# Two more key tiles of the softmax denominator are added on VectorE before the ones products

**Trace summary.** One profiled execution on the slowest core, in us unless ns is written; L12 is line 12 of the kernel. 1 busy time (PEld: TensorE's weight loads), 2 busy tenths in 40 slices (PEclk: granted clock), 3 DMA queues, 4 the chain that ended last, 5 costly groups with the idle time before them and its releaser, 6 DMA issues. The chain is left out here.

```text
span 1191.5 us, 21543 instructions
## 1 busy us (share of the span) xinstructions
PE 1152.7 (97%) x6731; PEld 1021.9 (86%) x6732; DVE 490.9 (41%) x1057; ACT 458.8 (39%) x845; POOL 535.1 (45%) x526
## 2 busy tenths in 40 slices
PE   5999999999999999999999979999999999999995
PEld 4878787799999999999999868888888888888874
DVE  6767676553453444445456452111111111111720
ACT  4666766543434343343433222223222222322221
POOL 6767777590020020201056368800635799703712
PEclk9999999999999999999999999999999999999998
DMA  5665555400010010100024365111515555114964
GB/s 145 180 176 165 145 139 142 154 1 1 1 54 1 0 53 0 53 0 27 27 71 132 134 208 176 39 49 35 185 44 185 185 184 186 35 44 136 349 187 71
DMA packets 84663, 122.14 MB, mean 103 GB/s; under 512 B 33408, under 2 KB 33408, under 8 KB 84608
## 3 DMA queue, kind: packets, MB, share of 16 engines
q1 hardware_dynamic: 65344, 78.35, 21.2%
q0 software_dynamic: 7168, 21.05, 5.9%
q10 hardware_dynamic: 12096, 22.03, 5.6%
HBM read 87.68 MB, written 33.72 MB: 102 GB/s over the span
## 5 line engine op out<-in xcount | busy, mean ns | idle before, releaser
L537 POOL TENSOR_TENSOR W<-raw,W 128x512 fp32r<-128x512 f32 x160 | 212.9, 1330 | 13.4
L535 POOL TENSOR_SCALAR W<-raw 128x512 fp32r<-128x512 f32 x160 | 101.7, 635 | 172.3 <-DMA raw<-w_all 170.9
L1071 DVE TENSOR_TENSOR hT_lo<-ps,hT_hi 128x512 fp32r<-128x512 f32 x82 | 52.8, 686 | 270.5 <-ACT hT_hi L767 270.5
L570 POOL DMA_INDIRECT x_sorted<-x,rows_of x30 | 30.4, 1012 | 279.2 <-DVE rows_of L1022 268.6
L713 ACT ACTIVATE h_abs<-ps 128x384 f32<-128x384 f32 x96 | 47.3, 492 | 235.3 <-PE ps L1400 225.0
L957 DVE SCALAR_TENSOR_TENSOR g_sb<-ps,h_abs 128x384 f32<-128x384 f32 x96 | 53.5, 557 | 197.2 <-ACT h_abs L717 195.9
L1485 PE MATMUL ps<-W,xs_hi 128*128 (+1 forms) x320 | 129.8, 406 | 3.8 <-DVE xs_lo L1065 3.6
L1398 PE MATMUL ps<-x_hi,W 128*128 128x384 f32 x384 | 131.4, 342 | 1.1 <-DVE g_sb L957 1.1
L1511 PE MATMUL ps<-W,hT_hi 128*128 (+1 forms) x328 | 128.6, 392 | 3.8 <-DVE hT_lo L1071 3.8
L1400 PE MATMUL ps<-x_hi,W 128*128 128x384 f32 x384 | 128.4, 334 | 0.0
L1399 PE MATMUL ps<-x_lo,W 128*128 128x384 f32 x384 | 128.4, 334 | 0.0
(11 more groups left out here) (248 smaller groups left out, 2463.5 us busy)
## 6 DMA issues: line engine op xcount, KB each, us to landing
raw<-w_all SPq DMA_DIRECT2D x80, 512.0 KB, 6.6
xs<-x_sorted ACTq DMA_DIRECT2D x40, 256.0 KB, 2.8
y_packed<-y_sb ACTq DMA_DIRECT2D x40, 256.0 KB
q_raw<-qT SPq DMA_DIRECT2D x64, 144.0 KB, 3.0
k_raw<-kT SPq DMA_DIRECT2D x64, 144.0 KB, 3.1
out<-y_high SPq DMA_DIRECT2D x18, 256.0 KB, 6.6
y_packed<-zeros SPq DMA_DIRECT2D x17, 256.0 KB, 4.2
v_sb<-v SPq DMA_DIRECT2D x32, 128.0 KB, 3.0
```

Of the source, the lines that this page charges most:

```text
L537: pool.tensor_tensor(W[:, buf, 1, at], raw[buf][c // 2][:, c % 2, :], hi.bitcast(FP32), ALU.subtract).then_inc(s_w, 1)
```

**Timings so far.**

| what | before |
| --- | --- |
| median of 3 runs | 1190.89 us |
| profiled execution, own time | 1193.28 us |
| its span in the profile | 1191.5 us |
| TensorE (PE) busy | 1152.7 us, 97% |
| VectorE (DVE) busy | 490.9 us, 41% |
| ScalarE (ACT) busy | 458.8 us, 39% |
| GpSimd (POOL) busy | 535.1 us, 45% |
| 140 to 180 us: PE, DVE, ACT, POOL busy | 39.98, 27.96, 27.27, 30.56 of 40 us |

**Task.**

```python
def _attn_ref(q, k, v):
    B, H, S, D = q.shape                      # 4, 8, 576, 64
    scores = scale * np.matmul(q, k.transpose(0, 1, 3, 2))
    mask = block_i >= block_j                 # blocks of 64 positions
    scores = np.where(mask, scores, -1000000000.0)
    scores = scores - np.max(scores, axis=-1, keepdims=True)
    attn = np.exp(scores)
    attn = attn / (np.sum(attn, axis=-1, keepdims=True) + 1e-09)
    return np.matmul(attn, v)

x = _attn_ref(q, k, v)                        # as rows (2304, 512)
h = x @ w_in
x = (np.maximum(h, 0.0) + np.log1p(np.exp(-np.abs(h)))) @ w_out
out = _moe2_ref(x, ...)                       # 8 experts, the top two of each row
```

**Modification.** A new step on VectorE, `fold_short`, adds the two shortest key tiles of each head onto the third, in place: tile 3 (192 columns, 128 partitions) and then tile 4 (64 columns, 64 partitions). It runs in the even round after the pair's value products, behind the third of the five row maxima; the last pair's runs in the first group of the projection. `total` waits for it and streams tiles 0 and 2 only. The second matrix of ones, `ones_short`, goes away with its two memsets.

```diff
+            def fold_short(h):
+
+                p, rows = probs(h), SEQ - 4 * P
+                dve.wait_ge(s_o, pairs_done(h))
+                to = PT_AT[2] + P
+                dve.tensor_tensor(p[:, to:to + SEQ - 3 * P], p[:, to:to + SEQ - 3 * P],
+                                  p[:, PT_AT[3]:PT_AT[3] + SEQ - 3 * P], ALU.add).then_inc(s_short, 1)
+                dve.wait_ge(s_short, 2 * h + 1)
+                to = PT_AT[2] + 2 * P
+                dve.tensor_tensor(p[0:rows, to:to + rows], p[0:rows, to:to + rows],
+                                  p[0:rows, PT_AT[4]:PT_AT[4] + rows], ALU.add).then_inc(s_short, 1)
+
             dve.memset(v_sb[SEQ - 4 * P:P, :, 4, :], 0.0).then_inc(s_v_ones, 1)
             dve.memset(ones_v, 1.0).then_inc(s_v_ones, 1)
-            dve.memset(ones_short[0:SEQ - 4 * P, :], 1.0).then_inc(s_v_ones, 1)
-            dve.memset(ones_short[SEQ - 4 * P:P, :], 0.0).then_inc(s_v_ones, 1)
...
                     if n == 1 and r % 2 == 1 and r >= 3:
                         norm((r - 3) // 2)
+                    if n == 2 and r % 2 == 0 and r >= 2:
+                        fold_short(r - 2)
+                        fold_short(r - 1)
...
                     softplus(g, f)
+                    if not routes and f == 0:
+                        fold_short(HEADS - 2)
+                        fold_short(HEADS - 1)
...
                 pe.wait_ge(s_o_sb, j + 1)
                 pe.wait_ge(s_fold, 2 * j + 2)
+                pe.wait_ge(s_short, 4 * j + 4)
                 for a in range(2):
-                    tiles = ((0, 2), (0, 2, 3, 4))[a]
+                    tiles = (0, 2)
                     for t in tiles:
                         for h in (2 * j, 2 * j + 1):
                             o, p = stream(h, a, t)
-                            last = mm(o, ones_short if t == QT - 1 else ones_v, p, start=t == 0, stop=t == tiles[-1])
+                            last = mm(o, ones_v, p, start=t == 0, stop=t == tiles[-1])
                 last.then_inc(s_total, 1)
```

More of the change, by code:

```diff
@@ L223, in build @@
         hT_hi = sb("hT_hi", [P, EFF], FP32R)
-        ones_v, ones_short = (h_sb[:, SEQ + n * DH:SEQ + (n + 1) * DH] for n in range(2))
+        ones_v = h_sb[:, SEQ:SEQ + DH]
         den = h_sb[:, 0:SEQ].rearrange("p (a n) -> p a n", a=2)
@@ L270, in build @@
         s_o_sb = sem("s_o_sb")
+        s_short = sem("s_short")
         s_total = sem("s_total")
@@ L405, in _ @@
                 if h == 1:
-                    sp.wait_ge(s_v_ones, 5)
+                    sp.wait_ge(s_v_ones, 2)
                     for u in range(SLOTS - 1):
@@ L1323, in weigh_ready @@
             def weigh_ready(j):
-                wait(pe, s_v_ones, 5 if j == 0 else 0)
+                wait(pe, s_v_ones, 3 if j == 0 else 0)
                 for h in (2 * j, 2 * j + 1):
```

**After the run.** The edit cost 5.6% of the run time.

The kernel with the change takes 1258.61 us (median of 4 runs, 1257.5 to 1259.75), beside 1190.88 us for the kernel before on the same chip: a ratio of 1.0564, 95% interval 1.0546 to 1.0582, or 67.7 us slower.

The account below looks back on a forecast made before the run. TensorE was taken to bound the attention stage. To 1190.9 us came 60 for 13 pairs at 4.65 each and some 10 for the last three: 1261, predicted as 1260 us, range 1222 to 1277.

Parts of the forecast that it names:

- Saving of the shorter ones products: In `total` on TensorE: 256 of 1152 columns go away, about 0.48 us for each of 16 pairs, 7.7 us in all.
- Four waits for a pair: Before `total`: first addition starts at 159.5 us, three more each wait for a 1.42 us GpSimd operation; 5.1 us late.
- The additions' own times: On VectorE: about 0.36 us for 192 columns and 0.23 for 64, 1.2 us for four.
- the step that failed: Between VectorE's additions: GpSimd, working without a gap, gets in each time, so three additions cost 3 x 1.42 us.
- The clock: In `total` after its wait: products counted as 0.48 us shorter, with no term for a slower TensorE clock.
- The sum: Per pair in the attention stage: 5.1 us late start less 0.48 us shorter products, 4.65 us more.
- The last pairs: Last three pairs, with less GpSimd work or beside the first projection: some 10 us together, after 60 for 13 pairs.
- The way to the other side: Additions wait for GpSimd once or never, end before 159.5 us; full 7 us gained, 1184 us; chance of faster 0.09.

**Why the prediction was right, and where its parts were off.**

The prediction was 1260 us, and 1258.6 was measured. The main cause of the 67.7 us is the one forecast: the four additions on VectorE read both operands from SBUF, three of them wait for the operation that GpSimd is running, and TensorE's products with ones (`total`) wait for the additions, 51.5 us over 16 pairs. What was wrong is the number of waits in a pair, and what TensorE's clock does behind a wait; these two errors nearly cancel, so the closeness of the number is partly luck. With GpSimd held still while the additions ran, and nothing else changed on VectorE or TensorE, the same additions took 0.42, 0.22, 0.34 and 0.22 us in place of 1.12, 1.30, 0.34 and 1.30, and the kernel took 1199.8 us. With one operand taken from PSUM, beside a busy GpSimd, operations of the same shapes in the same place took 0.34 to 0.36 us for 192 columns and 0.21 to 0.22 for 64, and the kernel 1203.3 us though it streamed all 1152 columns. The Trainium skill says the same in "SBUF — State Buffer", section "Who interferes with whom": an instruction of VectorE with two SBUF inputs contends with a GpSimd instruction that reads SBUF, one with at most one SBUF input outside the two-port modes does not, and the order of issue decides who blocks. These runs agree, with the durations above.

- **Saving of the shorter ones products.** Forecast: 0.48 us for a pair, for 256 columns of 1152. With the clock kept up by added work the products took 1.73 us in place of 2.17, so 0.44. The step held, but only at the full clock.
- **Four waits for a pair.** Forecast: `total` starts 5.1 us late, as each of the four additions waits for one operation of GpSimd. The wait was 3.27 us, with three operations of GpSimd waited for. The additions' own times, put at 0.36 and 0.23 us, were right: 0.34 and 0.22 with GpSimd still, though the one row named for them, 384 columns in 0.557 us, does not give them by itself. The third addition was issued at 164.71 us, just behind a short one and 0.07 us ahead of GpSimd's next operation, and took 0.34 us. That GpSimd gets in between every two operations of VectorE was the step that failed. It was read from one pair of subtractions, where GpSimd's operation was issued at 223.36 us, while the first subtraction still ran (223.17 to 223.73): there GpSimd was ahead of the second, here it was not ahead of the third addition.
- **The clock.** The prediction had the ones products at full speed, without a reason given. In the pair looked at, after 3.27 us without work, the granted clock was 0.50, the level of 1.2 GHz, and they took 3.30 us, 1.13 more than before where 0.44 less was due. With 14 products that nobody reads put into the wait the clock stayed at 1.00, the ones products took 1.73 us and the kernel gained 17 us. The Trainium skill, "TensorE: Matmul & The Clock Gate", section "What's actually happening", has the clock gated by how busy TensorE has been; the trace agrees, 1.00 ahead of the standstill and 0.50 behind it.
- **The sum.** 4.65 us for a pair were forecast. The pair looked at went from 13.37 to 17.83 us, 4.46 more: 3.27 of waiting and 1.13 of slower products make 4.40. The mean of the first 13 pairs is 17.79; their products took 2.93 us in the mean, 0.77 more than before, and the remaining 0.4 us falls behind them, where the half clock goes on in some pairs. One part was 1.8 us too high, the other was missing and worth 1.6, so the total came out near for partly the wrong reasons. In all, 51.5 us of the 67.7 are waits; the other 16 are the clock, less the columns.
- **The last pairs.** 60 us were forecast for 13 pairs and about 10 for the last three; measured from end to end of the ones products, it was 57.0 and 10.2. The last pair alone waits 5.14 us: its additions stand behind VectorE's first step of the projection, and beside GpSimd's splitting of weights.

The rows of the kernel before from which the failed step can be read, the two subtractions and GpSimd's operations:

```profile
223.17 1.98 DVE L932 TENSOR_TENSOR x_lo<-xT,x_hi 128x384 fp32r<-128x384 f32 x2
223.36 2.78 POOL L547 TENSOR_TENSOR probsT<-probsT 128x448 f32<-128x448 f32 x2 [6.83 <-PE ps L1340]
```

The way to the other side, with no waits for GpSimd and 1184 us, did not come even when GpSimd stood still during the additions: TensorE then still waited 0.40 us for them in each pair, which is nearly what the shorter products gave back (0.44), and 5.15 us in the last.

**What to carry to other kernels.**

Before work goes from TensorE to VectorE, look at what GpSimd does in that stretch: a VectorE operation with two SBUF operands beside a gapless GpSimd is to be costed at up to GpSimd's operation (three of four took 1.12 to 1.30 us here, beside operations of 1.4), not at its own 0.22 to 0.34 us, unless one operand can be in PSUM or GpSimd's work can be moved. And when a new wait stops the engine that bounds the stage, price the stretch behind it at half TensorE's clock as well: here that added 1.6 us to a wait of 3.3. A wait of 0.33 to 0.40 us did not bring it about.

**What the hardware showed that was not expected.**

A VectorE operation that is issued right behind another short one can get ahead of GpSimd: 0.07 us earlier was enough (164.71 against 164.78), while one issued 0.17 us after GpSimd's (163.47 against 163.30) waited for all of it. The kernel before already had this in 14 of its rounds: behind a cast that had waited for GpSimd (1.12 us, to 161.01 us in the round shown), a subtraction of five columns, with both operands in SBUF, was issued 0.01 to 0.03 us ahead of GpSimd's next operation and took 0.17 us. One such round:

```profile
161.04 0.17 DVE L908 TENSOR_TENSOR max_cols<-neg_max,max_cols 128x5 f32<-128x5 f32 x1
161.06 1.45 POOL L517 TENSOR_TENSOR k_two<-k_raw,k_one 64x576 fp32r<-64x576 f32 x1
```

That cast reads one operand from SBUF and not two, and it waited all the same (1.12 us, against 0.17 in rounds where GpSimd was not in its way); no run here varies its operands, so two SBUF operands are not shown to be the only case that waits.

And the clock can fall behind a standstill as short as 1.80 us: with one addition for each head, 14 pairs stood still for 1.79 or 1.80 us, and it fell in nine of them and not in the other five. It did not fall behind 0.40 us, in the kernel where GpSimd stood still.
